# Token lists built in quarters between the down products, with the one-hot spots made earlier

**Profile.** One profiled execution on the slowest core, in us unless ns is written; L12 is line 12 of the kernel. 1 busy time (PEld: TensorE's weight loads), 2 busy tenths in 40 slices (PEclk: granted clock), 3 DMA queues, 4 the chain that ended last, 5 costly groups with the idle time before them and its releaser, 6 DMA issues.

```text
span 789.5 us, 17507 instructions
## 1 busy us (share of the span) xinstructions
PE 697.1 (88%) x6581; PEld 624.0 (79%) x6581; DVE 655.2 (83%) x1241; ACT 476.2 (60%) x660; POOL 213.5 (27%) x185
## 2 busy tenths in 40 slices
PE   0577776189999999948999999999999999999997
PEld 0323232178888888847999999999999999999997
DVE  7999999989999999968888767867798687765662
ACT  7869998666667666543656555655555445445541
POOL 3000000111111111105153566533334322333422
PEclk9888998579999999978999999999999999999999
DMA  7463643017853333565776776777676566656730
GB/s 196 159 215 126 236 138 111 14 50 142 159 140 100 101 117 94 166 117 157 232 221 205 271 236 205 250 239 213 197 243 232 194 204 217 226 200 203 248 127 31
DMA packets 90900, 136.85 MB, mean 173 GB/s; under 512 B 22474, under 2 KB 70070, under 8 KB 90656
## 3 DMA queue, kind: packets, MB, share of 16 engines
q1 hardware_dynamic: 83680, 119.54, 49.9%
q0 software_dynamic: 7168, 16.64, 5.9%
HBM read 124.15 MB, written 14.01 MB: 175 GB/s over the span
## 4 chain that ended last, share of the span: by engine, by line
PE 53%; DVE 1%; DMA 1%; issue 0%; POOLq 0%; ACT 0%; POOL 0%; DVEq 0%
PE banks L1396 26%; PE banks L1351 25%; PE banks L1337 2%; DMA mix_rows<-xbuf,lists 1%; DVE mix_spot L1588 0%; PE banks L1329 0%; PE banks L1319 0%; POOLq L1100 0%; DVE mix_y L1711 0%; DVE mix_rank L1549 0%; DVE mix_running L1540 0%; PE banks L1311 0%; DVE mix_xT_lo L1696 0%; DVE mix_entry L1569 0%; ACT mix_xT_hi L1442 0%
## 5 line engine op out<-in xcount | busy, mean ns | idle before, releaser
L1351 PE MATMUL banks<-mix_xT_hi,w_hi 128*128 128x240 f32 x576 | 158.7, 276 | 0.2 <-DVE mix_xT_lo L1696 0.2
L1351 PE MATMUL banks<-mix_xT_hi,w_lo 128*128 128x240 f32 x576 | 158.4, 275 | 0.0
L1351 PE MATMUL banks<-mix_xT_lo,w_hi 128*128 128x240 f32 x576 | 158.3, 275 | 0.0
L1396 PE MATMUL banks<-w_hi,mix_hT_hi 128*128 128x384 f32 (+3 forms) x384 | 134.1, 349 | 0.0
L1396 PE MATMUL banks<-w_lo,mix_hT_hi 128*128 128x384 f32 (+3 forms) x384 | 130.0, 339 | 0.0
L1396 PE MATMUL banks<-w_hi,mix_hT_lo 128*128 128x384 f32 (+3 forms) x384 | 130.0, 339 | 0.0
L1435 ACT ACTIVATE mix_hT_hi<-banks 128x480 fp32r<-128x480 f32 x96 | 54.9, 572 | 112.5 <-PE banks L1351 109.0
L1351 PEld LDWEIGHTS banks<-mix_xT_hi,w_hi 128*128 128x128 f32 x576 | 109.1, 189 | 0.5 <-issue 0.4
L1351 PEld LDWEIGHTS banks<-mix_xT_lo,w_hi 128*128 128x128 f32 x576 | 109.1, 189 | 0.0
L1351 PEld LDWEIGHTS banks<-mix_xT_hi,w_lo 128*128 128x128 f32 x576 | 109.0, 189 | 0.0
L1687 DVE SCALAR_TENSOR_TENSOR mix_hT_lo<-banks,mix_hT_hi 128x480 fp32r<-128x480 f32 x96 | 62.7, 654 | 47.2 <-ACT mix_hT_hi L1435 47.2
(11 more groups left out here) (230 smaller groups left out, 1432.7 us busy)
## 6 DMA issues: line engine op xcount, KB each, us to landing
raw<-w1b SPq DMA_DIRECT2D x16, 1536.0 KB, 7.4
raw<-w2b SPq DMA_DIRECT2D x16, 1536.0 KB, 6.7
A<-w2a_t SPq DMA_DIRECT2D x8, 1536.0 KB, 8.4
raw<-w1a SPq DMA_DIRECT2D x8, 1536.0 KB, 7.6
raw<-w2a SPq DMA_DIRECT2D x8, 1536.0 KB, 7.2
ring<-a SPq DMA_DIRECT2D x9, 864.0 KB, 5.0
qk<-q SPq DMA_DIRECT2D x48, 96.0 KB, 2.3
qk<-k SPq DMA_DIRECT2D x48, 96.0 KB, 2.3
```

The lines of the kernel that those rows point to most:

```text
L1351: last = pe.matmul(pU[g % TURNS][:, n * N:(n + 1) * N], w1p[m][:, b, c, f * P:(f + 1) * P], xT[s][:, c, 0:N], start=(c == 0 and (s, m) == ...
L1396: last = pe.matmul(pD[0:m, half, 0:ph.width], hT[s][:, f, half * P:half * P + m], w2p[w][:, b, f, 0:ph.width], start=(f == 0 and (s, w) == ...
```

**Starting point.**

| what | before |
|---|---|
| median of 3 runs | 791.56 us (791.51 to 791.62) |
| profiled execution | 791.51 us, span 789.5 us |
| mean granted TensorE clock | 0.953 |
| busy: PE, DVE, ACT, POOL | 88%, 83%, 60%, 27% |
| chain that ended last: PE L1396, PE L1351 | 26%, 25% of the span |
| 380 to 600 us: PE busy, DVE busy, granted clock | 220.0 us, 172.8 us, 1.00 |

**Reference program.**

```python
def _moe2_ref(x, expert_emb, tau, w1, w2):
    xn = x / (np.linalg.norm(x, axis=-1, keepdims=True) + 1e-06)
    en = expert_emb / (np.linalg.norm(expert_emb, axis=-1, keepdims=True) + 1e-06)
    logits = xn @ en.T / tau
    expert_idx = np.argmax(logits, axis=1)
    ...
    gate_w = probs[np.arange(N), expert_idx]
    out = np.zeros((N, D), dtype=np.float32)
    for e in range(E):
        mask = expert_idx == e
        h = np.maximum(x[mask] @ w1[e], 0.0)
        out[mask] = gate_w[mask, None] * (h @ w2[e])
    return out
# the first mixture is the same with x @ w_gate as logits, for tokens with
# x @ w_skip > 0, and adds its result to x; E = 8, D = 384, F = 1024
```

**Modification.** The lists of a phase are no longer made in one run of 24 units behind the down products (or behind the turns of the next rows), but in four runs of 6 units, each after one `f` of 1 to 4 of the first half. The overflow lists in slot 7 of phase 1 go after `f` 4 to 7 of the second half. On VectorE, the `spots` in slot `close0` of phase 0 and slot 5 of phase 1 move from behind `hidden(slot, 3)` to in front of `lo_part1` and `hidden(slot, 2)`.

```diff
-            def list_behind_turns(ph, slot):
-                if (ph.n, slot.at) == (0, 2):
-                    list_over(ph, range(UNITS))
-                if (ph.n, slot.at) == (1, 0):
-                    list_tokens(phases[1], 2, 5, GATE, gated, range(UNITS))
-
-            def list_at_end(ph, slot):
-                if (ph.n, slot.at) == (0, "close0"):
-                    list_tokens(phases[1], 0, 2, ENTRY, listed, range(UNITS))
-                if (ph.n, slot.at) == (1, 5):
-                    list_tokens(phases[2], 0, 5, ENTRY, listed, range(UNITS))
-                if (ph.n, slot.at) == (1, 7):
-                    list_over(phases[2], range(UNITS))
+            def list_part(ph, slot, f):
+                if 1 <= f <= UNITS // CHUNK:
+                    units = range((f - 1) * CHUNK, f * CHUNK)
+                    if (ph.n, slot.at) == (0, "close0"):
+                        list_tokens(phases[1], 0, 2, ENTRY, listed, units)
+                    if (ph.n, slot.at) == (0, 2):
+                        list_over(ph, units)
+                    if (ph.n, slot.at) == (1, 0):
+                        list_tokens(phases[1], 2, 5, GATE, gated, units)
+                    if (ph.n, slot.at) == (1, 5):
+                        list_tokens(phases[2], 0, 5, ENTRY, listed, units)
...
                         if (half, f) in TURNS_AT and nxt is not None:
                             turn_next(before, nxt, half)
-                            if half == 0:
-                                list_behind_turns(ph, slot)
-                list_at_end(ph, slot)
+                        if half == 0:
+                            list_part(ph, slot, f)
+                        elif (ph.n, slot.at) == (1, 7) and f >= FC // 2:
+                            list_over(phases[2], range((f - FC // 2) * CHUNK, (f - FC // 2 + 1) * CHUNK))
...
                 if before is not None:
                     finish(before, oldest, 1)
+                if at == (0, "close0"):
+                    spots(phases[1])
+                if at == (1, 5):
+                    spots(phases[2])
                 if nxt is not None and at != (0, 0):
                     weights.lo_part1(dve, nxt, 0)
                 hidden(slot, 2)
                 if nxt is not None and at != (0, 0):
                     weights.lo_part1(dve, nxt, 1)
                 hidden(slot, 3)
-                if at == (0, "close0"):
-                    spots(phases[1])
-                if at == (1, 5):
-                    spots(phases[2])
```

**Estimate beforehand.** The prediction took TensorE to bound the kernel where the change acts: 791.6 us before, plus 2.5 for late splits and 1.4 for switches, gave 795.5 us, with 792.8 to 797.5 in 8 cases of 10.

**Outcome.** Run time went up by 0.52%.

| what | after |
|---|---|
| median of 4 runs | 795.41 us (795.05 to 796.33) |
| kernel before, beside it | 791.53 us (791.43 to 791.62) |
| ratio | 1.0052, 95% interval 1.004 to 1.0063 |
| profiled execution | 795.03 us, span 793.0 us |
| mean granted TensorE clock | 0.955 |

The changed kernel is slower by 3.9 us, 0.5%. These are lines of the page after: busy time by engine, and the chain that ended last, by engine and by line.

The account below looks back on a forecast made before the run.

Parts of the forecast that it names:

- TensorE bounds the mixtures: From 380 to 600 us TensorE is busy for all 220 us; only its added or removed time, or waits, count.
- The change takes no wait away: List matmuls were already issued behind finished operands, spots ending at 608.68 us and lists starting at 611.90: no wait disappears.
- the overflow lists of phase 2: These lists, moved within slot 7 of phase 1, should gain no wait.
- The late splits: Slots close0 and 5: spots delay third and fourth hidden splits; TensorE waits 0.6, in all about 1.2 us; both slots 2.5.
- The lists in pieces: Lists in four runs between down products: some 17 more switches back to float32 matmuls at 0.08 us each, 1.4 us.
- The way to the other side: Lists hide behind wide matmuls, 0.85 us in five places shrinks, splits late within slack: about 790 us; chance of faster 0.10.

**Why the prediction was right, point by point.**

**The whole: 795.5 us was forecast, 795.41 us measured.** The main cause is the order on VectorE. The spots (the comparisons from which the lists are made) stand in front of the third and the fourth hidden split in two slots, and TensorE waits for both splits in each. With the changed lists and spots kept, but the two hidden splits put ahead of the weight splits in those slots, the kernel took 792.56 us: 2.85 of the 3.9 us were gone, and with them every wait of TensorE in the mixtures. The rest is the lists in pieces.

**TensorE bounds the mixtures, so only its time and its waits count.** This held. VectorE's busy time stayed at 655 us (655.2 before, 655.1 after), and still the kernel became slower, because the order of the same work changed. The Trainium skill, in "TensorE: Matmul & The Clock Gate", section "Architectural detail: the array is 16× 32×32, not 1× 128×128", calls VectorE a strict first-in-first-out engine; the trace agrees, since the third split ran at 607.54 us, right behind the spots (602.40 us) and the weight split (605.87 us) put ahead of it.

**The change takes no wait away.** This held: from 380 to 760 us, where all the lists that the change moves are made, the kernel before has no wait of TensorE at all, so making the lists earlier had nothing to win. The slots that use the lists are no shorter beyond the 0.19 and 0.06 us that the two slots behind a listing slot lose because their first product no longer follows the lists. Nor did the overflow lists of phase 2 gain a wait, as forecast: the four waits for the late splits are the only ones in the mixtures.

**The late splits: 2.5 us were forecast, 2.8 us measured.** The prediction set the third split 0.6 us late and both together 1.2 us late in a slot. From the first down product to the first product of the seventh chunk the changed kernel took 610.48 - 604.53 = 5.95 us, and the kernel with the hidden splits ahead of the weight splits 607.62 - 602.99 = 4.63 us, so 1.32 us late in that slot, 0.78 of them at the third split. The time at which the fourth split is ready was forecast well (5.9 us behind the first down product in both); the time at which it is wanted was set 0.1 us too late, at 4.7 us. Over whole slots the two kernels differ by 1.33 us in slot 5 of phase 1 and by 1.49 us in close0, which the prediction took to be the same; twice its 1.2 us is 2.4, which it rounded up.

**The lists in pieces: 1.4 us were forecast, 1.2 us measured.** With the lists in four pieces each but nothing late, the kernel took 792.86 us, and its slots grew by 1.23 us: 17 more returns from a run of lists to float32 products, at 0.07 us each, where the prediction had 0.08. The two errors in size are of opposite sign, so that the sum came out within 0.1 us of the measured time is in part luck.

**The way to the other side did not happen.** It was that narrow list matmuls hide behind the wide products. A piece of six takes 0.22 us from its start to the next product (606.44 to 606.66), so four take 0.88 us, and in the kernel before the run of 24 in one piece took 0.85 us from 611.90 to 612.75. Nothing is hidden. Nor were the splits late by less than TensorE's slack, as the above 1.32 us show.

**What the prediction used but did not price:** the pieces also fill waiting time. It set the third split's wanted time 0.9 us later for three pieces of lists, but did not say what the late splits would cost without them. With the spots moved and the lists whole at the end, the kernel took 796.22 us and the two slots grew by 2.49 and 2.55 us. With the pieces between the products the late splits cost 2.8 us in place of these 5.0, so the pieces hid 2.2 us and cost 1.2. The two parts of the change are not independent. The pieces alone, with the spots where they were, are worst of all (799.81 us), since the first piece then waits 2.1 us for its spots, and in the profiled execution the clock falls behind it. That explains why a kernel with such pieces needs its spots early; that they had to be ahead of the hidden splits does not follow from it.

**What to carry to other kernels.**

When one engine is busy without a gap, look not at how much work a helper engine does but at the time at which each of its results is wanted, and subtract. In slot 5 of phase 1 the spots moved the fourth split by 3.5 us. It had been ready 2.4 us behind the first down product and was wanted 4.6 us behind it, so 2.2 us were slack and 1.3 us became waiting. Work that nobody waits for soon, as the splits of the next slot's weights here, is what can be put back behind work that is wanted. Narrow matmuls in pieces among wide float32 ones cost 0.07 us here for every switch back, and fill a wait only if there is one.

**What the runs showed of the hardware that was not expected.**

In the kernel with the lists in pieces and the spots where they were, a single wait of TensorE of 2.1 us was followed by half the granted clock, in both slots with such a wait. The first products after the wait still ran at full speed (0.34 us for the one at 611.61 us), and about 1 us later the clock was at 0.50 (0.52 us for the one at 612.72), for some 3 us. So a wait of 2.1 us cost 3.7 and 3.9 us in the two slots, against the kernel with the same pieces and no wait. In the kernel with the spots alone moved, a wait of 1.4 us and another of 0.6 two microseconds behind it left the clock at 1.00.

Only the profiled execution, at 800.81 us, shows when the clock fell. Of the other three, the mean over the execution is on record: 0.949 at 800.57 us, as in the profiled one, and 0.954 and 0.953 at 799.05 and 799.01 us. One fall less in the two faster ones would fit their times, but the mean clock varies as much between executions of the kernel before (0.952 to 0.958), so whether every such wait brings a fall stays open.
